# Two-layer feed-forward on gated linear attention: first two jobs reordered, low parts of the weights regrouped, two of four scalings of a job on GpSimd

## The edit

At the start the vector engine scans, chains and inverts job by job, and inverts by half of a chunk (LATER, EARLIER) instead of by unit; keys are turned before the scores, without waiting for the last scaling of the queries; most warm-up products go. The result of jobs 0 and 1 is split into high and low parts before the picking and not behind it, so that `pick_rows` runs twice, on the high and on the low part. In the first block the casts and low parts of later pieces move to other slots, one piece moves from one engine to the other in each group, two loads are issued later, and five splits of x move to later slots. From job 5 on GpSimd makes the two multiplications by the running product.

```diff
-    CAST_AT = {0: 6, 1: 7, 4: 8, 5: 9, 6: 10, 7: 11, 8: 12, 9: 13, 10: 14, 11: 15}
-    POOL_LOWS = {0: None, 1: None, 2: None, 3: None, 8: 5, 9: 6, 12: 9, 13: 10}
+    CAST_AT = {0: 6, 1: 7, 3: 8, 4: 9, 5: 10, 6: 11, 7: 12, 8: 13, 9: 14, 10: 15}
+    POOL_LOWS = {0: None, 1: None, 2: None, 3: None, 9: 5, 10: 6, 13: 9, 14: 10}
-    DVE_LOWS = {0: (4, 5), 1: (6,), 2: (7,), 7: (10,), 8: (11,), 11: (14,), 12: (15,)}
+    LOADS_HELD = (9, 13)
+    DVE_LOWS = {0: (4, 5), 1: (6,), 2: (7,), 4: (8,), 7: (11,), 8: (12,), 12: (15,)}
+    POOL_SCALES = 5
+    SPLITS_LATER = {(1, 0, 0): 11, (2, 0, 0): 19, (2, 0, 1): 24, (2, 0, 2): 24, (2, 1, 0): 25}
 ...
 # GpSimd
+            def scale_by_running(d):
+                F = halves(running[:, d % 2, :])
+                Q, K = halves(q_of(d)), halves(k_of(d))
+                pool.wait_ge(qk_loaded[d % NB], load_count(d, 2))
+                pool.wait_ge(scanned, d + 1)
+                slot = turned_at(d) - 3
+                pool.wait_ge(g_lo_ready, slot + 2)
+                if slot in STATES_AT:
+                    pool.wait_ge(state_steps, steps_after(STATES_AT[slot]))
+                nc.gpsimd.tensor_tensor(K[:, :, 0, :], K[:, :, 0, :], F[:, :, 0, 0:HALF],
+                                        ALU.mult).then_inc(prepared_by_pool, 1)
+                nc.gpsimd.tensor_tensor(Q[:, :, 1, :], Q[:, :, 1, :], F[:, :, 1, 1:SEG],
+                                        ALU.mult).then_inc(prepared_by_pool, 1)
 ...
-            for i in range(W_SLOTS):
-                load(i)
-                if i in (1, 3):
-                    scale(i // 2)
+            load(0)
+            load(1)
+            scale_keys(0)
+            scale_queries(0)
+            scale_keys(1)
+            load(2)
+            load(3)
+            scale_queries(1)
             for i in range(LAYERS * STEPS):
+                if i == STEPS:
+                    for d in range(POOL_SCALES, JOBS):
+                        scale_by_running(d)
                 split(i)
-                load_next(i)
+                if i - 1 in LOADS_HELD:
+                    load_next(i - 1)
+                if i not in LOADS_HELD:
+                    load_next(i)
 ...
 # ScalarE
-            for d in range(FIRST_JOBS):
-                copy_y(d)
+            make_high_y(0)
             cast_weights(3, 0)
+            make_high_y(1)
 ...
 # VectorE
-            for d in range(FIRST_JOBS):
-                scan_decay(d)
-                invert(d, 0)
-                invert(d, 1)
-            for d in range(FIRST_JOBS):
-                chain_decays(d)
+            scan_decay(0)
+            chain_decays(0)
+            invert(0, LATER)
+            invert(0, EARLIER)
+            scan_decay(1)
+            invert(1, LATER)
+            chain_decays(1)
+            invert(1, EARLIER)
             dve.wait_ge(masks_ready, MASKS_MADE)
-            for d in range(FIRST_JOBS):
-                mask_scores(d)
-                carry_state(d)
+            mask_scores(0)
+            carry_state(0)
+            carry_state(1)
+            mask_scores(1)
+            make_low_y(0)
             scan_decay(2)
-            invert(2, 0)
+            make_low_y(1)
             for k in PICK_ORDER:
-                split_picked(k)
-            invert(2, 1)
+                copy_picked(k)
+            invert(2, LATER)
+            make_low(0)
+            invert(2, EARLIER)
             chain_decays(2)
-            make_low(0)
 ...
 # TensorE
-            warm_up(13)
+            warm_up(11)
             pe.wait_ge(masks_ready, IDENT_MADE)
+            turn_keys(0)
             score(0)
-            turn_keys(0)
-            warm_up(2)
             update_states(0)
-            warm_up(2, o_ps[2])
+            turn_keys(1)
+            update_states(1)
             score(1)
-            turn_keys(1)
-            warm_up(1, a_ps)
-            update_states(1)
             attend(0)
             attend(1)
             pe.wait_ge(picks_made, 1)
             pe.wait_ge(y_copied, 1)
-            pick_rows(0, 0)
-            pick_rows(0, 1)
+            pe.wait_ge(y_low_ready, 1)
+            for x, to, done in ((x_hi, picked_high, picked), (x_lo, picked_low, low_picked)):
+                pick_rows(0, 0, x, to, done)
+                pick_rows(0, 1, x, to, done)
             pe.wait_ge(y_copied, 2)
-            pick_rows(1, 2)
-            pick_rows(1, 1)
+            pick_rows(1, 2, x_hi, picked_high, picked)
+            pick_rows(1, 1, x_hi, picked_high, picked)
+            pe.wait_ge(y_low_ready, 2)
+            pick_rows(1, 2, x_lo, picked_low, low_picked)
+            pick_rows(1, 1, x_lo, picked_low, low_picked)
```

More of the change, by code:

```diff
@@ L67, in feed_forward_on_attention @@
     IDENT_MADE, MASKS_MADE = 2, 8
+    EARLIER, LATER = 0, 1
+    POOL_SCALES = 5
     MOVES = 5
@@ L169, in feed_forward_on_attention @@
             for i in range(n if layer == 0 else 1):
-                if layer == 0:
+                if (blk, i, k) in SPLITS_LATER:
+                    slot = SPLITS_LATER[blk, i, k]
+                elif layer == 0:
                     slot = min(ATTEND_SLOT[2 * (first + i) + (1 if k else 0)] + 3, STEPS * blk - LAG - 1)
@@ L216, in feed_forward_on_attention, with first_y_of, first_y @@
         y_pair = sb("y_pair", [ROWS, 2, QK])
-        pick = x_raw[0:ROWS].rearrange("p k t -> p (k t)")[:, 0:len(PICKS) * P].rearrange("p (i c) -> p i c", c=P)
+        pick = g_hi[0:ROWS].rearrange("p s t -> p (s t)")[:, 0:len(PICKS) * P].rearrange("p (i c) -> p i c", c=P)
+        def first_y_of(x, d):
+            return x[0:ROWS, 1].rearrange("p k t -> p (k t)")[:, d * QK:(d + 1) * QK]
+        def first_y(x, d, half):
+            return first_y_of(x, d).rearrange("p (i r t) -> p i r t", i=GROUPS, r=2)[:, :, half, :]
         h_ps = [bank(f"h_ps{i}") for i in range(2)]
@@ L238, in feed_forward_on_attention @@
         prepared = sem("prepared")
+        prepared_by_pool = sem("prepared_by_pool")
         turned = sem("turned")
@@ L246, in feed_forward_on_attention @@
         picked = sem("picked")
+        low_picked = sem("low_picked")
+        y_low_ready = sem("y_low_ready")
         y_ready = sem("y_ready")
@@ L297, in prepared_after, with pool_prepared_after @@
         def prepared_after(d):
-            return sum(6 if e < FIRST_JOBS else 4 for e in range(d + 1))
+            return sum(2 if e >= POOL_SCALES else 4 for e in range(d + 1))
+        def pool_prepared_after(d):
+            return 2 * max(0, d + 1 - POOL_SCALES)
         def q_of(d):
@@ L346, in scores_of, with picked_high, picked_low @@
             return (scores if d % 2 == 0 else part)[:, head, 0:HQ]
-        def picked_x(k):
+        def picked_high(k):
             return (s_ps[0], s_ps[1], a_ps)[k][:, 0:UT]
+        def picked_low(k):
+            return (h_ps[1], o_ps[2], o_ps[0])[k][:, 0:UT]
         def attends_with_next(d):
@@ L527, in load_next, with scale_keys @@
                     load(i + W_SLOTS)
-            def scale(d):
+            def scale_keys(d):
                 F, G = halves(running[:, d % 2, :]), halves(decay_of(d))
@@ L535, in scale, with scale_queries @@
                 nc.gpsimd.tensor_tensor(Q[:, :, 1, :], Q[:, :, 1, :], F[:, :, 1, 1:SEG], ALU.mult).then_inc(prepared, 1)
[L536 to L542, removed]
+                pool.wait_ge(inverted, 2 * d + 1)
+                nc.gpsimd.tensor_tensor(K[:, :, 1, :], K[:, :, 1, :], G[:, :, 1, 1:SEG], ALU.mult).then_inc(prepared, 1)
+            def scale_by_running(d):
[11 more added lines that the diff above has]
+                                        ALU.mult).then_inc(prepared_by_pool, 1)
+            def scale_queries(d):
+                Q, G = halves(q_of(d)), halves(decay_of(d))
+                pool.wait_ge(inverted, 2 * d + 2)
+                nc.gpsimd.tensor_tensor(Q[:, :, 0, :], Q[:, :, 0, :], G[:, :, 0, 0:HALF], ALU.mult).then_inc(prepared, 1)
             nc.gpsimd.memset(ident[:], 0.0).then_inc(masks_ready, 1)
@@ L582, in copy_y @@
                     act.wait_ge(scores_ready, d + 2)
-                if FIRST_JOBS <= d < 2 * FIRST_JOBS:
-                    act.wait_ge(picked, KT)
                 wait(act, x_moved[d % 2], 16 * MOVES * (d // 2 - 1))
@@ L657, in make_picks, with make_high_y @@
                 made.then_inc(picks_made, 1)
+            def make_high_y(d):
+                act.wait_ge(y_ready, d + 1)
+                nc.scalar.copy(first_y(x_hi, d, 1), result_of(d, 1))
+                nc.scalar.copy(first_y(x_hi, d, 0), result_of(d, 0)).then_inc(y_copied, 1)
             def cast_picked(k):
                 act.wait_ge(picked, PICK_ORDER.index(k) + 1)
-                nc.scalar.copy(x_hi[:, 0, k, 0:UT], picked_x(k)).then_inc(x_hi_ready, 1)
+                nc.scalar.copy(x_hi[:, 0, k, 0:UT], picked_high(k)).then_inc(x_hi_ready, 1)
             make_picks()
@@ L665, in _ @@
             cast_weights(0, 0)
+            copy_turned(1)
             cast_weights(1, 0)
-            copy_turned(1)
```

(69 more changed lines are left out.)

## What the kernel has to compute

```python
def _attn_ref(q, k, v, alpha):            # B, H, S, D = 4, 8, 768, 48
    for t in range(S):
        state = alpha[:, :, t, :, None] * state + np.einsum('bhd,bhe->bhde', k[:, :, t], v[:, :, t])
        y[:, :, t] = np.einsum('bhd,bhde->bhe', q[:, :, t], state)

x = y.transpose(0, 2, 1, 3).reshape(3072, 384)
h = x @ w_in                              # (384, 2048)
x = np.maximum(0.01 * h, h) @ w_out       # (2048, 384)
h = x @ w2_in
out = np.where(h > 0, h, np.exp(np.minimum(h, 0)) - 1) @ w2_out
```

## Baseline

| | |
|---|---|
| time, median of 3 runs | 886.15 us (885.93 to 886.58) |
| profiled execution: its time / its span | 884.96 us / 883.2 us |
| PE busy | 873.2 us, 99% |
| DVE busy | 496.1 us, 56% |
| ACT busy | 298.2 us, 34% |
| POOL busy | 73.6 us, 8% |
| granted TensorE clock | 0.999 of full speed |
| chain that ended last | PE 97%, POOL 1%, DVE 1% |

### Profiler output for the unedited kernel

One profiled execution on the slowest core, in us unless ns is written; L12 is line 12 of the kernel. 1 busy time (PEld: TensorE's weight loads), 2 busy tenths in 40 slices (PEclk: granted clock), 3 DMA queues, 4 the chain that ended last, 5 costly groups with the idle time before them and its releaser, 6 DMA issues.

```text
span 883.2 us, 16813 instructions
## 1 busy us (share of the span) xinstructions
PE 873.2 (99%) x6836; PEld 731.4 (83%) x6836; DVE 496.1 (56%) x920; ACT 298.2 (34%) x571; POOL 73.6 (8%) x80
## 2 busy tenths in 40 slices
PE   8989999999999999999999999999999999999998
PEld 6989888888888888888888888888888888888886
DVE  8798786666566656542142654455454454444443
ACT  4543232323323322322344433323333323332322
POOL 8340000000000000000156300000000000000000
PEclk9999999999999999999999999999999999999999
DMA  8674322323222221300233200200200200200101
GB/s 233 186 198 122 94 68 60 91 52 91 70 75 87 50 51 55 90 10 10 72 95 102 89 1 1 72 1 0 72 1 1 72 0 1 72 1 0 37 1 36
DMA packets 50428, 53.48 MB, mean 61 GB/s; under 512 B 8880, under 2 KB 44080, under 8 KB 50352
## 3 DMA queue, kind: packets, MB, share of 16 engines
q1 hardware_dynamic: 47232, 39.39, 16.0%
q0 software_dynamic: 2560, 12.58, 4.8%
q10 hardware_dynamic: 560, 0.43, 0.1%
HBM read 38.62 MB, written 9.44 MB: 54 GB/s over the span
## 4 chain that ended last, share of the span: by engine, by line
PE 97%; POOL 1%; DVE 1%; ACT 0%; issue 0%; DVEq 0%; POOLq 0%
PE h_ps L1053 15%; PE o_ps L1068 15%; PE h_ps L1055 15%; PE h_ps L1054 15%; PE o_ps L1070 15%; PE o_ps L1069 15%; PE s_ps L997 2%; PE s_ps L929 1%; PE a_ps L940 1%; PE s_ps L1023 1%; PE h_ps L1078 1%; POOL w_lo L520 1%; PE a_ps L969 0%; PE s_ps L969 0%; PE h_ps L969 0%
## 5 line engine op out<-in xcount | busy, mean ns | idle before, releaser
L848 DVE TENSOR_TENSOR g_lo<-g,g_hi 128x512 fp32r<-128x512 f32 (+1 forms) x208 | 135.4, 651 | 233.6 <-ACT g_hi L623 98.6
L1053 PE MATMUL h_ps<-x_hi,w_hi 128*128 128x512 f32 (+1 forms) x624 | 236.5, 379 | 2.5 <-POOL w_lo L520 2.2
L1068 PE MATMUL o_ps<-g_hi,w_hi 128*128 128x512 f32 (+1 forms) x624 | 234.4, 376 | 0.0
L1070 PE MATMUL o_ps<-g_hi,w_lo 128*128 128x512 f32 (+1 forms) x624 | 232.7, 373 | 0.0
L1069 PE MATMUL o_ps<-g_lo,w_hi 128*128 128x512 f32 (+1 forms) x624 | 232.7, 373 | 0.0
L1055 PE MATMUL h_ps<-x_hi,w_lo 128*128 128x512 f32 (+1 forms) x624 | 232.7, 373 | 0.0
L1054 PE MATMUL h_ps<-x_lo,w_hi 128*128 128x512 f32 (+1 forms) x624 | 232.6, 373 | 0.0
L1053 PEld LDWEIGHTS h_ps<-x_hi,w_hi 128*128 128x128 f32 x624 | 117.3, 188 | 24.1 <-POOL w_lo L520 3.0
L1068 PEld LDWEIGHTS o_ps<-g_hi,w_hi 128*128 128x128 f32 x624 | 117.5, 188 | 21.4
L1070 PEld LDWEIGHTS o_ps<-g_hi,w_lo 128*128 128x128 f32 x624 | 117.5, 188 | 20.9
L1055 PEld LDWEIGHTS h_ps<-x_hi,w_lo 128*128 128x128 f32 x624 | 117.4, 188 | 20.9
(11 more groups left out here) (106 smaller groups left out, 464.2 us busy)
## 6 DMA issues: line engine op xcount, KB each, us to landing
w_raw<-w_layers POOLq DMA_DIRECT2D x32, 384.0 KB, 4.1
q_k_decay<-qkd SPq DMA_DIRECT2D x32, 224.0 KB, 4.1
x_raw<-x_mid SPq DMA_DIRECT2D x6, 768.0 KB, 5.9
x_mid<-y_out SPq DMA_DIRECT2D x5, 768.0 KB, 4.2
q_k_decay<-qkd SPq DMA_DIRECT2D x16, 227.5 KB, 3.2
q_k_decay<-qkd SPq DMA_DIRECT2D x32, 112.0 KB, 2.7
v_t<-v_pairs SPq DMA_DIRECT2D x16, 192.0 KB, 4.2
x_raw<-y_pair SPq DMA_DIRECT2D x64, 48.0 KB, 1.9
```

The costliest lines, as they stand in the source:

```text
L848: nc.vector.tensor_tensor(g_lo[:, j % G_SLOTS, 0:n], g[:, s, 0:n], g_hi[:, j % G_SLOTS, 0:n].bitcast(F32), ALU.subtract).then_inc(g_lo_rea ...
L1053: mm(ps, w_hi[:, m, cols], x_hi[:, blk % 2, k, 0:n], start=(k == 0), stop=False)
L1068: mm(ps, w_hi[:, m, cols], g_hi[:, s, 0:n], start=(m == 0), stop=False)
L1070: last = mm(ps, w_lo[:, m, cols], g_hi[:, s, 0:n], start=False, stop=(m == STEPS - 1))
```

## Measured

Run time stayed within half a per cent, down by 0.23%.

The changed kernel takes 884.55 us (median of 18 runs, 882.79 to 885.69), the kernel before 886.19 us (885.51 to 888.61) in the same comparison. The ratio is 0.9977 with a 95% interval of 0.9970 to 0.9983. The ratio stands for 2.0 us less and the two medians differ by 1.6 us, where 3.4 us were forecast.

What follows compares the result with a forecast made beforehand. The prediction took TensorE, busy for 99% of the span, to bound the kernel. Gains of 1.6 + 0.6 + 1.2 = 3.4 us from 886.15 us gave 882.7 us, range 880.8 to 884.6 us.

Steps and rivals of the forecast that it cites:

- TensorE bounds the kernel and only the start and gaps count: Whole kernel: TensorE is busy for 99% of the span, so the change wins only at the start and in first-block gaps.
- the waits for GpSimd's low parts: First block, 40 to 60 us: earlier casts and splits take away most of three TensorE waits, 2.2 us in all; 1.6 us.
- the scaling on GpSimd: From job 5 on: half the scalings go to GpSimd, removing most of one 0.7 us wait on VectorE's scaling; 0.6 us.
- the start gives 1.2 us: Before the first product: splitting before picking shortens the chain of pick, cast and subtraction behind the last attention; 1.2 us.
- The sum: Whole kernel: 1.6 + 0.6 + 1.2 = 3.4 us won, from 886.15 to 882.7 us.
- The way to the other side: From job 5 on: GpSimd's multiplications cost 19 jobs 0.7 us each, 13.3 us, giving 896.7 us; slower by over 0.2%: 0.05.

## Afterwards

### Why the prediction was right in its direction and too large

The change took 2.0 us by the ratio, where 3.4 us were forecast, and its 884.55 us lie within the range of 880.8 to 884.6 us by 0.05 us. That it lies inside is luck: one of the three terms was not paid, and the other two, paid for other reasons than given, came out 0.55 us larger together. In what follows a slot is one first and one second product, and the offset of a slot is how much later (plus) or earlier (minus) its second product starts than in the kernel before.

**The main cause.** The change gained about what was forecast in the blocks and nothing at the start, because warm-up products between the steps of the first two jobs are gone and TensorE's clock falls there. TensorE was busy for 1.60 of 3 us from 9 to 12 us; the granted clock then fell from 1.00 to 0.50 and stayed there for 13.7 us in the profiled execution. From the last attention of the first jobs to the first product it took 6.08 us instead of 4.68 us, and at slot 3 the kernel was 1.25 us behind. With five warm-up products put back the clock held through the first two jobs, until 19.3 us, then was at 0.50 for 3.4 us, and the same way took 4.86 us. In three variants with the same start the clock was at 0.50 for 10.2 us, and slot 3 was level with before (+0.03 to +0.16 us). With warm-up products in every gap, so that the clock stayed at 1.00, it took 3.53 us and slot 3 was 1.15 us ahead. Taking five such products from the kernel before made it 2.9 us slower (889.27 against 886.35 us, ratio 1.0020 to 1.0041). The medians show the two lengths of the slow stretch as well: of the changed kernel's own 18 runs, the eight with a mean clock of at most 0.993 have a median of 884.85 us, the ten with 0.994 or 0.995 one of 883.68 us. How long the clock stays down in a given execution, the runs do not explain.

A late load has a small share beside it: ScalarE's cast of a weight piece stands ahead of the high part of the first result and waited for its load until 18.54 us, and behind it TensorE waited 0.24 us, only in the profile of the changed kernel.

**That TensorE bounds the kernel and only the start and gaps count**: right. From slot 24 to the last slot the offset stays between -1.50 and -1.55 us.

**That the waits for GpSimd's low parts give 1.6 us**: about right, 1.96 us, and made up otherwise than argued. The slots from 5 to 10 won 2.81 us and slot 13 gave 0.85 us back. With the old slots of casts and low parts put back alone, this stretch won only 0.24 us, so the new slots carry 1.72 us. But the largest wait was no matter of lateness alone: GpSimd's low part took 3.23 us instead of 1.84 us because VectorE's split of x met it (1.90 instead of 0.43 us), and moving either of the two ends that. Of the 0.85 us, 0.36 us are GpSimd's multiplications, as below. The rest is VectorE's list, which is full there: its reciprocal ahead of the split that TensorE waits for ended at 66.39 us instead of 67.44, 1.05 us earlier, while TensorE came to slot 13 1.56 us earlier. This last is read from the timelines alone. Where the splits stand has no part in it: with all five back at their old slots, slot 13 gave back 0.83 us.

**That the scaling on GpSimd takes away the wait of 0.7 us**: the size was right (0.79 us won), the cause wrong. With all scalings back on VectorE the 0.79 us stayed won; with the later splits undone instead, 0.65 us did. Either edit was enough. GpSimd's multiplications cost 0.36 us in slot 13, where one of them took 1.54 us beside a split that took 0.79 us. The kernel without them took 883.11 us, no more than the changed one.

**That the start gives 1.2 us, since splitting before picking shortens the chain**: this is the step that failed. It came out as 1.25 us lost in the profiled execution and as nothing, within 0.16 us, in three others of the same start. The sum took each step of TensorE at the speed of before, though the change removes products whose only work was to keep that speed. The shorter chain itself was real: with the clock at 1.00 all the way, the way from the last attention to the first product was 1.15 us shorter than before (3.53 for 4.68 us). The attention also began 0.67 us earlier (18.10 for 18.77 us), and so slot 0 was 2.22 us ahead; half of that was lost again by slot 3, in a wait of 1.0 us for VectorE's scaling of job 2. This is one execution, with a load that came 2.4 us earlier than in the changed kernel; the twelve runs of that kernel have a median of 883.60 us, the five of them with a mean clock of 1.000 one of 882.39 us.

**The sum**: -1.25 + 1.96 + 0.79 = 1.5 us in the profiled executions, for 3.4 us forecast. With the start level with before, as in the three other profiles, the same sum is 2.6 to 2.7 us. The two groups of the changed kernel's runs lie 1.3 and 2.5 us below the kernel before (884.85 and 883.68 against 886.19 us), close to these two sums. The gap to the forecast is the start.

**The way to the other side**, that GpSimd's multiplications arrive late or slow VectorE, and each of 19 jobs waits 0.7 us: they did slow VectorE once, for the 0.36 us in slot 13, and TensorE never waited for them.

### What to carry to other kernels

Products that nobody reads can be valuable in a start that waits: in the kernel before, five of them were worth 2.9 us. Before removing such products, look at the granted clock of the stretch, and price every step behind it at the lower level too. Compare the start of one and the same product along two timelines: it separates effects of 0.3 us that the medians of noisy runs cannot. Take the difference between two slots, though, and not the whole offset: the start of the same code differed by 1.2 us between executions, and putting products back seemed to win 1.1 us that three kernels without them had too. Where GpSimd and VectorE both take much longer than usual at one time, suspect that they hold each other up; here moving either of the two was enough.

### What the runs showed of the hardware

The clock fell although no single gap was long: in the changed kernel the waits of TensorE ahead of the fall were 0.36, 0.93 and 0.96 us. It came back late: PE was busy for 2.93 of 3 us from 15 to 18 us and for all 5 us from 21 to 26 us, and the clock was at 0.50 until 26.0 us. The same start, in three variants of the changed kernel, spent 10.2 us at 0.50 instead of 13.7 us; their first products began at 23.60 to 23.75 us instead of 24.40 us. The length of the slow stretch thus differs between executions of the same code and brings a spread of about 1.2 us at slot 3, and as much in the medians of the two groups of runs.

GpSimd's subtraction that makes a low part (128x768, two inputs) took 3.23 us beside VectorE's (128x256, two inputs), which took 1.90 us; apart they took 1.84 and 0.43 us. Beside VectorE's reciprocal, which has one input, GpSimd's took 1.84 us as well.
